# Second-stage inverse transform: 128-row blocks instead of 96-row pairs as the stationary operand

## What was changed

The y step of groups 1 to 11 takes its rows in blocks of 128 rather than 96. A block boundary falls inside a side, so neighbouring blocks both add to the columns of the side that they share, accumulating in PSUM. The number of rows of a group (576 or 528) is no multiple of 128: its last block is the last 128 rows of the group, which repeat rows of the block before, and a matrix of its own has zeros against the repeated ones. The constant matrix `const_y_sb` grows from 96 x 94 to 128 x 611 values (`Y_COLS` = 10 sides for the three kinds of full block, and 3 for the two kinds of last block). Group 0 keeps its six 96-row matmuls for each half. The rows in `v_rows` are now ordered side by side, real and imaginary part of a side next to each other (the inverse matrix `inv` is permuted for it), so that a group's rows are contiguous.

```diff
--- before.py
+++ after.py
...
 BLOCK_SIDES = [(b * P // HROWS, -(-(b + 1) * P // HROWS)) for b in range(BLOCKS)]
 BLOCK_AT = [sum(HROWS * (e - a) for a, e in BLOCK_SIDES[:b]) for b in range(BLOCKS + 1)]
 VC_PAIRS = 6
+Y_AT = [sum(N1 * (e - a) for a, e in BLOCK_SIDES[:b]) for b in range(BLOCKS + 1)]
+
+Y_REST = {12 * HROWS % P: Y_AT[BLOCKS], 11 * HROWS % P: Y_AT[BLOCKS] + 2 * N1}
+Y_COLS = Y_AT[BLOCKS] + 3 * N1
 VC_FIRST = 8
 
 TURN_UNIT = 12
...
 PRIME = 4
 
 
-def first_pair(g):
-    return (FIRST[g] % SEQ) // PAIR_TOK
-
-
-def pair_count(g):
-    return -(-(FIRST[g] % SEQ + 2 * HALF[g]) // PAIR_TOK) - first_pair(g)
+def first_side(g):
+    return (FIRST[g] % SEQ) // N1
+
+
+def side_count(g):
+    return -(-(FIRST[g] % SEQ + 2 * HALF[g]) // N1) - first_side(g)
 
 
 class Spectral:
...
         y_ps = bank[6:8]
 
         const_full = sb(ctx, "const_full", [P, FULL_COLS])
-        const_y_sb = sb(ctx, "const_y_sb", [ROWS, PAIR_TOK])
+        const_y_sb = sb(ctx, "const_y_sb", [P, Y_COLS])
         sign_sb = sb(ctx, "sign_sb", [P, K1])
         alpha_sb = sb(ctx, "alpha_sb", [P, FT])
         rest_sb = sb(ctx, "rest_sb", [P, FT])
...
         const_a_sb = sb(before, "const_a_sb", [P, BLOCK_AT[BLOCKS]])
         before.close()
 
-        vc = sb(ctx, "vc", [ROWS, VC_PAIRS, DIM])
+        vc = sb(ctx, "vc", [P, VC_PAIRS, DIM])
         in_hi = sb(ctx, "in_hi", [P, 2, KD, GMAX], F32R)
         in_lo = sb(ctx, "in_lo", [P, 2, KD, GMAX], F32R)
         g_scope = ExitStack()
...
 
             def load_vc(g):
                 sp.wait_ge(y_done, g * KD)
-                at, count = first_pair(g), pair_count(g)
-                for c in range(2):
-                    row = at * HROWS + c * SROWS
-                    sp.dma_start(vc[c * HROWS:(c + 1) * HROWS, 0:count, :],
-                                 v_rows[FIRST[g] // SEQ][row:row + count * HROWS, :]
-                                 .rearrange("(j r) d -> r j d", r=HROWS)).then_inc(vc_loaded, 16)
+                rows = side_count(g) * HROWS
+                src, full = v_rows[FIRST[g] // SEQ][first_side(g) * HROWS:first_side(g) * HROWS + rows, :], rows // P
+                sp.dma_start(vc[:, 0:full, :], src[0:full * P, :].rearrange("(b p) d -> p b d", p=P)
+                             ).then_inc(vc_loaded, 16)
+                sp.dma_start(vc[:, full, :], src[rows - P:rows, :]).then_inc(vc_loaded, 16)
 
             def store_c(dst, stored, g):
 
...
                         transform_ahead(u)
                 inverse_0(n)
 
-            def y_group(g, halves=range(KD)):
-
-                at, end = FIRST[g] % SEQ, FIRST[g] % SEQ + 2 * HALF[g]
-                for half in halves:
-                    pe.wait_ge(vc_loaded, 32 if g == 0 and half == 0 else 128 + 32 * g)
-                    if g == 0 and half == 1:
-                        pe.wait_ge(vc_last_loaded, 32)
-                    for j in range(pair_count(g)):
-                        low_end = (first_pair(g) + j) * PAIR_TOK
-                        a, b = max(at, low_end), min(end, low_end + PAIR_TOK)
-                        mm = pe.matmul(y_ps[half][:, a - at:b - at], vc[:, j, half * P:(half + 1) * P],
-                                       const_y_sb[:, a - low_end:b - low_end], start=True, stop=True)
+            def y_first(half):
+
+                pe.wait_ge(vc_loaded, 32 if half == 0 else 128)
+                if half == 1:
+                    pe.wait_ge(vc_last_loaded, 32)
+                for j in range(VC_PAIRS):
+                    a, b = j * PAIR_TOK, min(2 * HALF[0], (j + 1) * PAIR_TOK)
+                    mm = pe.matmul(y_ps[half][:, a:b], vc[0:ROWS, j, half * P:(half + 1) * P],
+                                   const_y_sb[0:ROWS, 0:b - a], start=True, stop=True)
+                mm.then_inc(y_done, 1)
+
+            def y_group(g):
+
+
+
+                at, lo, count = FIRST[g] % SEQ, first_side(g), side_count(g)
+                full, rest = divmod(count * HROWS, P)
+                pe.wait_ge(vc_loaded, 128 + 32 * g)
+                for half in range(KD):
+                    for b in range(full + 1):
+                        begin = (lo + b * P // HROWS) * N1
+                        if b < full:
+                            sides, first_col = BLOCK_SIDES[b % BLOCKS], Y_AT[b % BLOCKS]
+                            stop = begin + (sides[1] - sides[0]) * N1
+                        else:
+                            first_col, stop = Y_REST[rest], (lo + count) * N1
+                        t0, t1 = max(at, begin), min(at + 2 * HALF[g], stop)
+                        col = first_col + t0 - begin
+                        mm = pe.matmul(y_ps[half][:, t0 - at:t1 - at], vc[:, b, half * P:(half + 1) * P],
+                                       const_y_sb[:, col:col + t1 - t0], start=(b == 0), stop=(b == full),
+                                       skip_group_check=True)
                     mm.then_inc(y_done, 1)
 
             def up(n):
...
     c2, s2 = np.cos(ang2), np.sin(ang2)
     fwd = np.block([[c2, -s2], [s2, c2]])
     inv = np.block([[c2, s2], [-s2, c2]])
+
+    inv = inv.reshape(P, 2, N2).transpose(0, 2, 1).reshape(P, P)
     turned = -np.concatenate([inv[N2:], inv[:N2]])
 
     w = np.where(np.arange(K1) == 0, 1.0, 2.0)[:, None] / SEQ
-    y = np.zeros((2, 2, K1, 2, N1))
-    for s in range(2):
-        y[0, s, :, s, :] = w * c1.T
-        y[1, s, 1:, s, :] = -(w * s1.T)[1:]
+    y = np.zeros((2, K1, N1))
+    y[0] = w * c1.T
+    y[1, 1:] = -(w * s1.T)[1:]
+    y = np.kron(np.eye(SIDES), y.reshape(HROWS, N1))
+    ends = [y[SIDES * HROWS - P:, (SIDES - 2) * N1:].copy(), y[SIDES * HROWS - P:, (SIDES - 1) * N1:].copy()]
+    for m, rest in zip(ends, Y_REST):
+        m[:P - rest, :] = 0
+    y = np.concatenate([y[b * P:(b + 1) * P, N1 * i:N1 * e] for b, (i, e) in enumerate(BLOCK_SIDES)] + ends, axis=1)
     blob = np.zeros((P, C_COLS), np.float32)
 
     turned_rows = fwd.reshape(2, PAIRS, 2, P).transpose(0, 2, 1, 3).reshape(P, P)
...
```

More of the change, by code:

```diff
@@ L298, in by_side @@
             return ap.rearrange("p (r s) q -> p q s r", s=2)
+        first_rows = v_rows[0][0:VC_PAIRS * ROWS, :].rearrange("(j r) d -> r j d", r=ROWS)
         block = ctx.enter_context(nc.Block())
@@ L391, in _, with load_vc_part @@
                     load_w1(n // 2)
[L393 to L400, removed]
+            def load_vc_part(at, rows, half):
+                sp.dma_start(vc[at:at + rows, :, half * P:(half + 1) * P], first_rows[at:at + rows, :, half * P:(half + 1) * P]
+                             ).then_inc(vc_loaded, 16)
             for n in range(B_UNITS):
@@ L412, in _ @@
                 elif n == VC_FIRST:
-                    for c in range(2):
[L415 to L418, removed]
-                                     .rearrange("(j r) d -> r j d", r=HROWS)).then_inc(vc_loaded, 16)
+                    for s in f0.v_stored:
+                        sp.wait_ge(s, 32)
+                    for side in range(2):
+                        load_vc_part(side * HROWS, HROWS, 0)
             for n in range(B_HALF, B_UNITS - 1):
                 sp.wait_ge(f0.v_stored[n % f0.vs], 48)
-            for c in range(2):
-                for side in range(2):
-                    load_vc_part(sp, c, side, 1, 0, B_HALF - 1, vc_loaded)
+            for part in range(4):
+                load_vc_part(part * K1, (B_HALF - 1) * WIDE, 1)
             sp.wait_ge(f0.v_stored[(B_UNITS - 1) % f0.vs], 48)
-            for side in range(2):
-                load_vc_part(sp, 0, side, 1, B_HALF - 1, 1, vc_loaded)
+            for part in range(2):
+                load_vc_part(part * K1 + (B_HALF - 1) * WIDE, WIDE, 1)
             store_ahead(0)
@@ L702, in _ @@
             act.wait_ge(f0.v_stored[(B_UNITS - 1) % f0.vs], 48)
[L703 to L708, removed]
+            for part in range(2, 4):
+                at = part * K1 + (B_HALF - 1) * WIDE
+                act.dma_start(vc[at:at + WIDE, :, P:2 * P], first_rows[at:at + WIDE, :, P:2 * P]
+                              ).then_inc(vc_last_loaded, 16)
             for u in range(AHEAD_PART[0], AHEAD_PART[1]):
@@ L1161, in down_low @@
                     mm.then_inc(down_done, 1)
-            y_group(0, (0,))
+            y_first(0)
             for u in range(AHEAD_PART[0], AHEAD_PART[1]):
                 transform_ahead(u)
-            y_group(0, (1,))
+            y_first(1)
             for u in range(AHEAD_PART[1], AHEAD_PART[2]):
@@ L1283, in _constants @@
     sign = np.concatenate([-sign.T, sign.T]).astype(np.float32)
-    return blob, blob_1, blocks.astype(np.float32), full, y.reshape(ROWS, PAIR_TOK).astype(np.float32), sign, np.minimum(freq, SEQ - freq)
+    return blob, blob_1, blocks.astype(np.float32), full, y.astype(np.float32), sign, np.minimum(freq, SEQ - freq)
 def kernel(x, filt_r, filt_i, moe_w_in, moe_w_out, moe_alpha, moe2_w_in, moe2_w_out):
```

## The computation

```python
# x (2, 3008, 256), filt (1505, 256)
X = np.fft.rfft(x, axis=1)
Y = X * (filt_r + 1j * filt_i)[None, :, :]
y = np.fft.irfft(Y, n=3008, axis=1).reshape(6016, 256)
h = y @ moe_w_in                                  # (6016, 2048)
g = np.maximum(h, 0.0) + alpha * np.minimum(h, 0.0)
z = g @ moe_w_out                                 # (6016, 256)
h2 = np.maximum(z @ moe2_w_in, 0.0)
out = h2 * h2 @ moe2_w_out                        # (6016, 256)
```

## The kernel as it stood

| | before |
|---|---|
| median of 3 runs | 1120.15 us (1119.85 to 1120.54) |
| the profiled execution, its own time | 1120.44 us |
| its span in the profile | 1118.6 us |
| TensorE matmul busy | 1110.9 us, 99% |
| VectorE busy | 961.2 us, 86% |
| ScalarE busy | 662.8 us, 59% |
| GpSimd busy | 651.8 us, 58% |
| granted TensorE clock | 0.999 |
| chain that ended last, TensorE's share | 92% |
| of it the y step (L1095) | 3% |

### One profiled run, no edit

One profiled execution on the slowest core, in us unless ns is written; L12 is line 12 of the kernel. 1 busy time (PEld: TensorE's weight loads), 2 busy tenths in 40 slices (PEclk: granted clock), 3 DMA queues, 4 the chain that ended last, 5 costly groups with the idle time before them and its releaser, 6 DMA issues.

```text
span 1118.6 us, 17329 instructions
## 1 busy us (share of the span) xinstructions
PE 1110.9 (99%) x6965; PEld 992.0 (89%) x6965; DVE 961.2 (86%) x1099; ACT 662.8 (59%) x785; POOL 651.8 (58%) x479
## 2 busy tenths in 40 slices
PE   9999999999999999999999999999999999999998
PEld 8568999898999989999898999999999899999997
DVE  4748899989988998898988888888898888888887
ACT  5956566766655555555555565555556555555653
POOL 1826687777856557666657455455455555555453
PEclk9999999999999999999999999999999999999999
DMA  9873225144120431322318500110110110110100
GB/s 250 258 213 82 70 66 134 40 113 124 40 78 1 137 107 49 111 58 80 110 64 301 220 28 10 38 36 2 38 37 1 37 38 1 38 38 1 38 19 19
DMA packets 56696, 87.46 MB, mean 78 GB/s; under 512 B 4712, under 2 KB 44200, under 8 KB 56616
## 3 DMA queue, kind: packets, MB, share of 16 engines
q1 hardware_dynamic: 56416, 86.20, 26.0%
q10 hardware_dynamic: 200, 0.15, 0.0%
HBM read 53.04 MB, written 33.29 MB: 77 GB/s over the span
## 4 chain that ended last, share of the span: by engine, by line
PE 92%; DVE 4%; POOL 1%; ACT 1%; issue 1%; DMA 0%; DVEq 0%; ACTq 0%; POOLq 0%
PE bank L1117 15%; PE bank L1122 15%; PE bank L1118 14%; PE bank L1156 13%; PE bank L1145 13%; PE bank L1143 13%; PE bank L1095 3%; DVE g_lo L911 1%; PE bank L983 1%; PE bank L1038 1%; PE bank L1036 1%; DVE g_raw L926 1%; PE bank L1015 1%; PE bank L974 1%; PE bank L996 0%
## 5 line engine op out<-in xcount | busy, mean ns | idle before, releaser
L608 POOL TENSOR_TENSOR g_raw<-g_raw 128x250 f32<-128x250 f32 (+1 forms) x191 | 281.4, 1474 | 393.7 <-DVE g_raw L936 393.7
L911 DVE TENSOR_TENSOR g_lo<-g_raw,g_hi 128x1750 fp32r<-128x1750 f32 (+1 forms) x191 | 423.9, 2220 | 45.5 <-ACT g_hi L620 44.8
L746 ACT ACTIVATE g_raw<-bank 128x500 f32<-128x500 f32 (+1 forms) x384 | 226.4, 591 | 319.7 <-PE bank L1122 280.1
L620 ACT ACTIVATE g_hi<-g_raw 128x1750 fp32r<-128x1750 f32 (+1 forms) x191 | 318.9, 1670 | 51.1 <-POOL g_raw L611 49.9
L1145 PE MATMUL bank<-g_hi,w_lo 128*128 128x250 f32 (+1 forms) x1337 | 320.1, 279 | 0.0
L1143 PE MATMUL bank<-g_hi,w_hi 128*128 128x250 f32 (+1 forms) x1337 | 319.5, 279 | 0.0
L1117 PE MATMUL bank<-in_hi,w_hi 128*128 128x500 f32 (+1 forms) x768 | 302.2, 394 | 2.0 <-DVE g_raw L926 2.0
L1118 PE MATMUL bank<-in_hi,w_lo 128*128 128x500 f32 (+1 forms) x768 | 298.2, 388 | 0.0
L1145 PEld LDWEIGHTS bank<-g_hi,w_lo 128*128 128x128 f32 x1337 | 252.7, 189 | 7.5
L1143 PEld LDWEIGHTS bank<-g_hi,w_hi 128*128 128x128 f32 x1337 | 252.5, 189 | 7.4
L611 POOL TENSOR_TENSOR g_raw<-g_raw 128x250 f32<-128x250 f32 (+1 forms) x191 | 248.4, 1300 | 15.0
(11 more groups left out here) (87 smaller groups left out, 613.0 us busy)
## 6 DMA issues: line engine op xcount, KB each, us to landing
filt_b<-filt SPq DMA_DIRECT2D x36, 256.0 KB, 4.7
vc<-v_rows SPq DMA_DIRECT2D x22, 288.0 KB
v_rows<-v_out_b SPq DMA_DIRECT2D x24, 256.0 KB, 3.6
w_rows<-s_hi SPq DMA_DIRECT2D x8, 704.0 KB, 4.6
w_rows<-s_lo SPq DMA_DIRECT2D x8, 704.0 KB, 3.4
w_hi<-w_rows SPq DMA_DIRECT2D x8, 704.0 KB, 5.5
w_lo<-w_rows SPq DMA_DIRECT2D x8, 704.0 KB, 8.0
w_raw<-w SPq DMA_DIRECT2D x8, 512.0 KB, 5.8
```

The costliest lines, as they stand in the source:

```text
L608: pool.tensor_tensor(g_raw[:, r, T2, 0:h], g_raw[:, r, B22, 0:h], g_raw[:, r, T1N, 0:h], ALU.add).then_inc(t2_ready, 1)
L620: return act.activation(dst, src, ACT.Copy)
L746: act.activation(g_raw[:, r, 2 * j:2 * j + 2, 0:h], h_ps[j][:, 0:2 * h].rearrange("p (j d) -> p j d", j=2), ACT.Relu, scale=-1.0 if n < SL ...
L911: dve.tensor_tensor(g_lo[:, q, B11:T4 + 1, 0:h], g_raw[:, q, B11:T4 + 1, 0:h], g_hi[:, q, :, 0:h], ALU.subtract).then_inc(g_lo_ready, 1)
```

## Measured

Change in run time: -0.21%.

| | before | after |
|---|---|---|
| median of 12 runs each | 1120.0 us (1119.46 to 1120.69) | 1117.78 us (1116.96 to 1118.34) |
| ratio to before | 1 | 0.9979, 95% interval 0.9972 to 0.9987 |
| the profiled execution, its own time | 1120.44 us | 1117.87 us |
| its span | 1118.6 us | 1115.9 us |
| TensorE busy | 1110.9 us | 1107.9 us |

A forecast was written before the change was run, and what follows sets the result against it. The prediction took TensorE to bound the kernel in layer 1's stretch. Y steps 0.15 us shorter over 11 groups give 1.6 us, or 0.5 to 1 us if wider blocks pay overhead; it named 1118.9 us, range 1117.5 to 1120.4.

The forecast's parts named there:

- What bounds it: Layer 1's stretch: TensorE bounds, each y step (2.60 to 2.65 us) stands whole in the chain, any shortening comes off the end.
- The floor: Y step's narrow records: about 110 ns each, set by something other than columns; by columns 94 would take 81 ns.
- The size: Y steps of the 11 changed groups: 20 records for 24, 2.48 us each, 0.15 us less, 1.6 us in all.
- that discount: Y step's wider blocks: if they also pay some of the floor's overhead, 0.5 to 1 us of gain is left.
- Within 0.2%: Whole kernel: time within 0.2% of before, chance 0.72; faster by over 0.2% had 0.22, slower 0.06.
- The start: Kernel start: constant matrix grows from 35 KB to 306 KB; slack of nearly 6 us covers about 1 us added transfer.
- The overlap's price: Y step's shared sides: wider matmuls, 641 columns instead of 500 for each half of a group at position 504.

## Review

### Why the forecast was nearly right, and what it mis-sized

The main cause of the 2.2 us: the y steps of groups 1 to 11 stand whole in TensorE's stream, on the chain that sets the end, and each fell from 24 records of a weight load and a matmul to 20. That took a step from 2.64 to 2.44 us in the mean (29.01 and 26.80 us over eleven steps), 2.2 us in all, of which 2.1 us show in the distance from the first step to the last (462.79 to 460.71 us). The median fell from 1120.0 to 1117.78 us, ratio 0.9979 (0.9972 to 0.9987).

- **What bounds it: right.** What the y step loses came off the end one for one. With the new row order and the grown matrix but six 96-row matmuls again, that distance was 462.79 us once more and the ratio 0.9997 (0.9988 to 1.0006). The one-for-one holds for small cuts only: with one matmul left for each half, GpSimd and VectorE took over the chain and 17.7 of 21.8 us came off.
- **The floor: right in kind.** The forecast held that records of few columns cost 110 ns whatever their columns. Scanned in one kernel, records of 188, 160 and 141 columns took 159, 136 and 120 ns, and from 128 columns down to 16 the weight loads followed each other 112 ns apart whatever the columns. It left open what sets the floor. With 64 instead of 128 columns of weights, neighbouring 94-column records started 80 or 81 ns apart instead of 111 or 112, so it is the weight load. The Trainium skill, "TensorE: Matmul & The Clock Gate", section "LDWEIGHTS (loading the stationary operand)", says that a load takes its number of columns divided by 1.2 in ns, whatever the rows; by that, an estimate, 128 columns take 107 ns. The loads here are 111 or 112 ns apart, 5 ns more, and the measurement decides. That rows don't matter agrees: with 128 rows for 96 a step took 2.60 to 2.65 us (2.74 once), as before.
- **The size: what was mis-sized.** The sum gave 2.48 us for a y step and 1.6 us over 11 groups, and two things made the forecast of the gain too small. First the floor. 110 ns was a whole step divided by 24, but a step's ends overlap its neighbours, once a step however many records it has; from load to load inside it the price is 111.7 ns. An estimate with that price: 24 records before are 2.68 us; 8 narrow ones, 4 of 188 columns (159 ns) and 8 of 141 (120 ns) after are 2.49 us. Both are above the measured steps (2.64 and 2.44 us) by about the same overlap, and the difference, 0.19 us, times 11 is 2.1 us, what the distance from the first step to the last lost (462.79 to 460.71 us). Second, the forecast took a part back "if blocks wider than the floor also pay some of its overhead", which would have left 0.5 to 1 us, and then named 1118.9 us, 1.25 us under before, between the two. Nothing of that discount shows: a record pays either its columns or the load.
- **The chances.** The 1117.78 us lie close to the lower end of the stated range (1117.5). "Within 0.2%" had most of the weight (0.72), and the ratio came out at 0.21% faster, just on the other side; its interval, 0.13 to 0.28%, reaches to both sides, so which of the two came true is not settled. Without the discount the forecast would have stood at 1118.5 us, still within 0.2%, but nearer to the edge, and the two chances should then have been nearer to each other.
- **The start: right.** The matrix of 306 KB landed 5.6 us after its issue, as the one of 35 KB did, and delayed nothing. The changed profile is even 0.75 us ahead at the first transform; that is the warm-up (5.16 to 6.71 us for the same 16 records across the profiles), and no effect of the change.
- **The overlap's price**, counted at 141 columns a half, is real: with each block cut to its own columns, which leaves out a part of the sums, the distance from the first step to the last fell by another 2.2 us (460.71 to 458.53), and the kernel took 1115.29 us.

A placement of the blocks that has no 188-column block and no matrix of its own for the rest (five sides in every two blocks, last block 96 rows) took 1116.3 us beside 1117.6 for the changed kernel, with y steps of 2.27 to 2.30 us.

### What to carry to other kernels

Where float32 matmuls change their stationary operand every time, price each record as the larger of the weight load (111 to 112 ns here for 128 columns) and 0.83 ns a column of the moving operand plus 3 ns. Take these prices from starts inside a row of such records: a short step divided by its records comes out lower (107 to 110 ns here). By these prices, cutting the number of records pays until they are about 130 columns wide, and then columns count again, so place overlaps so that no block stands far above that. Keep the contraction of neighbouring matmuls over 64 rows, with zeros if need be, and count a change to 64 columns of weights and back as about 0.3 us. To judge a change of 0.2%, measure a stretch of the trace between two fixed points of the in-order stream (0.1 us from profile to profile here) rather than the span, whose warm-up alone varies by 1.5 us.

### What the runs showed of the hardware that was not expected

A last matmul of 64 rows or fewer between matmuls of 128 rows costs 0.5 us inside a y step with two of them, and 65 rows cost nothing extra; 64, 48, 32 and 16 rows gave the same 2.78 to 2.81 us against 2.27 to 2.29 (2.91 us in group 5, whose step is about 0.1 us longer in every kernel). One such block of 48 rows in seven of eleven groups turned a kernel that should have been the fastest into one slower than the kernel before (1120.64 us, 1116.42 with 96 rows in its place). Between the two kernels the distance from the first y step to the last differs by 4.5 us, so with what lies just behind the step it is 0.65 us for each of the seven steps, about 0.3 us a matmul. The weight loader stood idle ahead of the 48-row loads, 2.0 us over 28 of them, and waited 0.4 us over 176 loads of 128 rows. The Trainium skill, "TensorEngine Tiling (Array Packing)", section "Key Properties", says that switching the array between tiling modes drains TensorE; the step between 64 and 65 rows agrees with a mode that depends on whether the rows fit in half of the array, though no run here shows the mode itself.

A change in the number of columns of weights costs as well. With 64 of 128 columns in every matmul of a y step, so that the step has one change at its start and one at its end, the loader stood idle for 1.4 us over the 264 loads, and layer 1's first matmul behind the step took 0.42 us in the chain instead of 0.26:

```profile
L1096 PEld LDWEIGHTS bank<-const_y_sb,vc 96*64 96x64 f32 x264 | 20.6, 137 | 1.4
```

An estimate of the whole: at 81 ns for a record of 94 columns and 58 ns for one of 64 or fewer (the distance between loads of 64 columns in a row of such records) the eleven steps would be worth 9.5 us less than at 111.7 ns a record. The distance from the first step to the last lost 6.1 us. The other 3.4 us are 0.3 us a step, 0.15 us a change; a 48-row matmul, which is two changes, cost about 0.3 us.
